# Three tiles of the first expert, gathered from what seven of nine chunks have ranked, worked on while the last chunk is ranked

**Trace summary.** One profiled execution on the slowest core, in us unless ns is written; L12 is line 12 of the kernel. 1 busy time (PEld: TensorE's weight loads), 2 busy tenths in 40 slices (PEclk: granted clock), 3 DMA queues, 4 the chain that ended last, 5 costly groups with the idle time before them and its releaser, 6 DMA issues.

```text
span 1098.4 us, 22493 instructions
## 1 busy us (share of the span) xinstructions
PE 1048.2 (95%) x6189; PEld 871.6 (79%) x6190; DVE 583.3 (53%) x1185; ACT 394.6 (36%) x725; POOL 247.1 (22%) x452
## 2 busy tenths in 40 slices
PE   5799999999999999999982999999999999999997
PEld 4688888888888888888872888888888888888886
DVE  6866767767676767677644433424333342342521
ACT  3443434433344334443330433323333332332521
POOL 2463211202121212212023112221221222122211
PEclk9899999999999999999995999999999999999999
DMA  7541242212222222222002444313323232232110
GB/s 234 186 150 59 68 76 76 67 62 62 76 77 67 53 71 76 77 71 55 20 30 66 145 153 142 127 51 112 124 96 124 78 134 67 76 124 85 32 40 30
DMA packets 43574, 96.71 MB, mean 88 GB/s; under 512 B 10254, under 2 KB 10382, under 8 KB 43536
## 3 DMA queue, kind: packets, MB, share of 16 engines
q1 hardware_dynamic: 32192, 75.51, 21.9%
q0 software_dynamic: 9248, 20.70, 5.9%
q10 hardware_dynamic: 2096, 0.04, 0.1%
HBM read 76.66 MB, written 20.60 MB: 89 GB/s over the span
## 4 chain that ended last, share of the span: by engine, by line
PE 93%; DVE 3%; DMA 2%; issue 1%; ACT 1%; POOLq 0%; ACTq 0%; POOL 0%; DVEq 0%
PE Y_ps L408 38%; PE H_ps L408 37%; PE T L400 6%; PE S_ps L455 3%; PE X_ps L400 3%; PE X_ps L465 3%; PE S_ps L400 2%; PE L_ps L492 1%; DVE wx L682 1%; DMA stage<-in_moe_w_out 0%; DMA wg<-in_moe_w_output_gate 0%; DMA prob<-x_rows,slot_rec 0%; DVE cen L727 0%; DVE nmax_h L714 0%; DMA route_table<-rec,posi 0%
## 5 line engine op out<-in xcount | busy, mean ns | idle before, releaser
L408 PE MATMUL Y_ps<-wx,dh 128*128 (+1 forms) x1216 | 386.0, 399 | 1.9 <-DVE dl L682 1.9
L408 PE MATMUL H_ps<-wx,xh 128*128 (+1 forms) x1216 | 335.0, 397 | 3.5 <-DVE xl L682 2.1
L408 PEld LDWEIGHTS H_ps<-wx,xh 128*128 128x128 f32 x1216 | 224.3, 190 | 47.1 <-issue 2.7
L408 PEld LDWEIGHTS Y_ps<-wx,dh 128*128 128x128 f32 x1216 | 220.2, 188 | 48.7 <-issue 7.5
L408 PE MATMUL Y_ps<-wx,dl 128*128 (+1 forms) x608 | 237.6, 391 | 0.0
L408 PE MATMUL H_ps<-wx,xl 128*128 (+1 forms) x608 | 188.1, 391 | 0.0
L682 DVE TENSOR_TENSOR wx<-stage,wx (+1 forms) x63 | 76.5, 1224 | 131.3 <-ACT wx L635 130.7
L408 PEld LDWEIGHTS H_ps<-wx,xl 128*128 128x128 f32 x608 | 114.7, 189 | 24.4
L408 PEld LDWEIGHTS Y_ps<-wx,dl 128*128 128x128 f32 x608 | 114.1, 188 | 24.9
L682 DVE TENSOR_TENSOR dl<-X_ps,dh 128x512 fp32r<-128x512 f32 x76 | 52.0, 684 | 77.3 <-ACT dh L554 77.3
L714 DVE TENSOR_REDUCE nmax_h<-H_ps 128x1 f32<-128x1024 f32 x36 | 44.1, 1224 | 89.9 <-PE H_ps L408 89.9
(11 more groups left out here) (178 smaller groups left out, 1292.9 us busy)
## 6 DMA issues: line engine op xcount, KB each, us to landing
stage<-in_experts SPq DMA_DIRECT2D x64, 512.0 KB, 3.2
stage<-in_q SPq DMA_DIRECT2D x36, 256.0 KB, 2.8
stage<-in_k SPq DMA_DIRECT2D x72, 128.0 KB, 3.1
stage<-in_v SPq DMA_DIRECT2D x36, 256.0 KB, 3.2
x_rows<-x SPq DMA_DIRECT2D x36, 256.0 KB, 2.0
stage<-in_moe_w_out SPq DMA_DIRECT2D x4, 512.0 KB, 3.9
stage<-in_moe_w_in SPq DMA_DIRECT2D x3, 512.0 KB, 8.2
slot_rec<-route_table POOLq DMA_DIRECT2D x40, 2.0 KB, 2.6
```

Of the source, the lines that this page charges most:

```text
L408: i = pe.matmul(acc[:, c0:c0 + HALF], x[:, kk, :], w(part, kk * cols + c0), start=first and x is hi and part == 0, stop=last and x is lo)
```

**Starting point.**

| | before |
|---|---|
| time, median of 3 runs | 1101.42 us (1099.52 to 1102.16) |
| time of the profiled execution | 1100.04 us |
| its span | 1098.4 us |
| granted TensorE clock, mean | 0.986 |
| PE matmul busy | 1048.2 us (95%) |
| DVE busy | 583.3 us (53%) |
| ACT busy | 394.6 us (36%) |
| POOL busy | 247.1 us (22%) |
| DMA moved | 96.71 MB |

**Computes.**

```python
# q, k, v: 8 x 8 x 576 x 64
attn = softmax(q_c @ k_c.T / 8)                       # per chunk of 64
x = (attn @ v_c) -> (4608, 512)
h = x @ w_in                                          # 512 x 1024
solu = h * softmax(h)
x = layernorm(solu) * g_ln @ w_out                    # 1024 x 512
logits = x @ w_gate                                   # 8 experts
e_idx = argmax(logits, axis=1)
gate_w = softmax(logits)[e_idx]
eom = sigmoid(x @ w_output_gate)
for e in range(8):                                    # w1: 512 x 1024, w2: 1024 x 512
    mask = e_idx == e
    out[mask] = gate_w[mask] * eom[mask, e] * (relu(x[mask] @ w1[e]) @ w2[e])
```

**Patch.** The first three slots (`EARLY`) are no longer read from the slot table. Their records are the first three blocks of 128 in the first expert's list; they are loaded after the seventh chunk's records are in `route_table`, and their rows are gathered by POOL during the last unit and after it (`gather_known`). `complete` counts how many of these three tiles are full by then (`skip`), and the table begins at slot 2 (`TABLED`) with what is left. The last two steps of the first stage are replaced by a `tail` on PE, ACT and DVE, in which the last products of the dense block, the first layer of slot 0, the last logits, the ranking, the slot table and slots 0 to 2 are interleaved by hand. The loads of the next expert's first six weight pieces wait for `i_act` alone, not for the whole table. The rows in `x_rows` are shifted by one, so that the zero row is row 0.

```diff
-SLOTS = -(-((TOK + NE * (P - 1)) // P) // 4) * 4
+EARLY = 3
+TABLED = 2
+KNOWN = NCH - 2
+EARLY = 3
+TABLED = 2
+KNOWN = NCH - 2
+SLOTS = -(-((TOK + NE * (P - 1)) // P + EARLY) // 4) * 4
...
+        xg_second = stage[:, 1, 0, :]
...
-            for c, u in [(NCH - 1, u) for u in range(UN)] + [(NCH, 0), (NCH, 1)]:
-                peeled(c, u)
-
-        def slot_steps(eng, step):
-
-
-            def first(c, u):
-                step(c, u, lambda k: 4 * c + u + k >= 0)
-            for c, u in [(-1, 3)] + [(0, u) for u in range(4)]:
-                first(c, u)
+            for u in range(UN):
+                peeled(NCH - 1, u)
+
+        def slot_steps(eng, step, begin):
+
+
+            for u in range(begin, 4):
+                step(0, u, lambda k: u + k >= 0)
...
+            sp.sem_inc(raw_in, PIECES * 16)
+            sp.wait_ge(tx_tp, 2)
+            sp.wait_ge(act_set, 1)
+            for i in range(RING - 2):
+                load_raw(RING + i, first_raw[i])
+            for i in range(RING - 2):
+                sp.wait_ge(first_raw[i], 16)
+                sp.sem_inc(raw_in, 16)
             sp.wait_ge(slots_set, 1)
-            sp.sem_inc(raw_in, PIECES * 16)
-            last = slot_steps(sp, slot)
+            for i in range(RING - 2, RING):
+                sp.wait_ge(raw_in, (RING + i) * 16)
+                load_raw(RING + i, raw_in)
+            last = slot_steps(sp, slot, TABLED)
...
-            rank(NCH)
-
-
-            pe.wait_ge(slots_set, 1)
+
+            def outputs(unit, b):
+
+                transposed(T1, [x2[b][:, kk * P:(kk + 1) * P] for kk in range(KD)], ident[:, :]).then_inc(x2_tp, 1)
+
+            def gathered(x):
+
+                transposed(S_ps, [x[:, kk * P:(kk + 1) * P] for kk in range(KD)], ident[:, :]).then_inc(tx_tp, 1)
+
+            def hidden(s):
+
+                for T, ev, tp, f0 in ((X_ps, h0_ev, g0_tp, 0), (T1, h1_ev, g1_tp, HALF)):
+                    pe.wait_ge(ev, s + 1)
+                    transposed(T, [hs[:, f0 + i * P:f0 + (i + 1) * P] for i in range(4)], ident[:, :]).then_inc(tp, 1)
+
+            def known(layer):
+                return lambda part, c0: wts(0, part, layer, c0, HALF)
+
+            def tail():
+
+                pe.wait_ge(x2_ev, NT - 1)
+                pe.wait_ge(dl0_ev, NT); pe.wait_ge(dl1_ev, NT)
+                pe.wait_ge(x2T_ev, NT - 2)
+                outputs(NT - 2, 0)
+                for kk in range(KF):
+                    if kk == 5:
+                        pe.wait_ge(xg_in[0], 16)
+                        pe.wait_ge(ssub, NT)
+                        gathered(xg[0])
+                    i = products(Y_ps, (dh, dl), DM, lambda part, c0: wts(1, part, 1, c0, HALF), kk, kk == 0, kk == KF - 1)
+                i.then_inc(mm2_done, 1)
+
+                pe.wait_ge(split, PIECES)
+                pe.wait_ge(tx_lo, 1)
+                pe.wait_ge(he_done, NT)
+
+                def first_layer(kk):
+                    return products(H_ps, (xh, xl), FF, known(0), kk, kk == 0, kk == KD - 1)
+                first_layer(0)
+                pe.wait_ge(x2_ev, NT)
+                pe.wait_ge(x2T_ev, NT - 1)
+                outputs(NT - 1, 1)
+                first_layer(1)
+                logits(NCH)
+                first_layer(2)
+                pe.wait_ge(lt_ev, NCH)
+                pe.transpose(LG, lt, ident[:, :]).then_inc(lg_tp, 1)
+                first_layer(3).then_inc(m1, 1)
+                pe.wait_ge(xg_in[1], 16)
+                gathered(xg_second)
+                rank(NCH)
+                hidden(0)
+            tail()
...
+                    if isinstance(s, int) and s < EARLY:
+                        w = known(0)
+                    else:
+                        if isinstance(s, int) and s == EARLY:
+                            pe.wait_ge(slots_set, 1)
+                        at = pe.value_load(i_buf[0:1, bass.ds(s - TABLED, 1)], min_val=0, max_val=NE - 1)
+                        pe.wait_ge(split, at * PIECES + KD)
+                        w = weights(at, 0)
                     pe.wait_ge(tx_lo, s + 1)
...
-            gates(NCH)
+
+            def rows(s):
+
+                act.wait_ge(tx_tp, s + 1)
+                copy(xh[:, :, :], quad(S_ps), tx_hi)
+
+            def relu(s):
+
+                act.wait_ge(m1, s + 1)
+                act.activation(hs[:, 0:HALF], H_ps[:, 0:HALF], ACT.Relu).then_inc(h0_ev, 1)
+
+            def hidden(s):
+
+                at_least(act, mm2_done, NT + s)
+                act.wait_ge(g0_tp, s + 1)
+                copy(dh[:, 0:4, :], quad(X_ps), g0_hi)
+                act.wait_ge(g1_tp, s + 1)
+                copy(dh[:, 4:8, :], quad(T1), g1_hi)
+
+            def scaled(c, u, has):
+                s = c * 4 + u
+                act.wait_ge(mm2_done, NT + s)
+                act.wait_ge(rec_in[(u + 3) % 4], uses(c, u - 1, 4) * 16)
+                if has(-3):
+                    act.wait_ge(out_st[(u + 1) % 4], uses(c, u - 3, 4) * 16)
+                else:
+                    act.wait_ge(st_x2[(u + 1) % 2], 16 * NT // 2)
+                act.activation(yb[(u + 1) % 2][:, :], Y_ps[:, :], ACT.Copy,
+                               scale=slot_rec[(u + 3) % 4][:, 2:3].bitcast(f32)).then_inc(y_ev, 1)
+
+            def tail():
+
+                dh_parts(NT)
+                act.wait_ge(mm1_done, NT)
+                rows(0)
+                act.wait_ge(mm2_done, NT)
+                act.wait_ge(xs_done, NT)
+                act.wait_ge(st_x2[1], (NT // 2 - 1) * 16)
+                act.wait_ge(x2_tp, NT - 2)
+                act.activation(x2[1][:, :], Y_ps[:, :], ACT.Copy, scale=xscale[:, 0:1]).then_inc(x2_ev, 1)
+                act.wait_ge(lt_done, NCH)
+                copy(lt, LT, lt_ev)
+                gate_exp(NCH)
+                relu(0)
+                gate_out(NCH)
+                rows(1)
+
+                hidden(0)
+                relu(1)
+                rows(2)
+                scaled(0, 1, lambda k: 1 + k >= 0)
+            tail()
...
+            def complete():
+
+                dve.wait_ge(rt_rec, KNOWN)
+                dve.tensor_scalar(skip_i[:, :], r_cnt[0:1, 0, 0:1], float(EARLY * P), None, ALU.min).then_inc(skip_d, 1)
+                dve.wait_ge(skip_d, 1)
+                dve.tensor_scalar(skip_i[:, :], skip_i[:, :], 7, None, ALU.arith_shift_right).then_inc(skip_d, 1)
+                dve.wait_ge(skip_d, 2)
+                dve.tensor_copy(skip[:, :], skip_i[:, :]).then_inc(skip_d, 1)
...
+            dve.wait_ge(mm2_done, NT - 1)
+            dve.wait_ge(dh1_ev, NT)
+            less(dl[:, 4:8, :], quad(T1), dh[:, 4:8, :], dl1_ev)
+            dve.wait_ge(dh0_ev, NT)
+            less(dl[:, 0:4, :], quad(X_ps), dh[:, 0:4, :], dl0_ev)
+            outputs(NT - 2)
+            dve.wait_ge(mm1_done, NT)
+            rows(0)
+            outputs(NT - 1)
+            choices(NCH)
+            relu(0)
+            rows(1)
             places(NCH)
...
+            dve.wait_ge(skip_d, 3)
+            link(dve.scalar_tensor_tensor(tiles[:, 0:1], tiles[:, 0:1], float(EARLY - TABLED), skip[:, :], ALU.add, ALU.subtract))
+            dve.tensor_scalar(act1[:, 1:], tiles[:, 1:], 0.5, None, ALU.is_gt)
             dve.tensor_scalar(gap, tiles, -1.0, float(NT), ALU.mult, ALU.add)
+            dve.tensor_scalar(skip1, skip[:, :], float(TABLED - EARLY), None, ALU.add)
+            link(dve.memset(act1[:, 0:1], 0.0))
+            link(dve.tensor_tensor_scan(rank, act1, zero, 0.0, ALU.add, ALU.add))
+            link(dve.tensor_tensor(acts, over(rank, NE), s_j[:, 0:NE, :], ALU.is_lt))
+            link(dve.tensor_reduce(ranks, acts, AX.X, ALU.add))
+            dve.tensor_scalar(i_act[:, :], ranks, float(NE - 1), None, ALU.min).then_inc(act_set, 1)
+            hidden(0)
+
             link(dve.tensor_tensor_scan(ends, tiles, zero, 0.0, ALU.add, ALU.add))
-
             link(dve.tensor_tensor(past, s_j[:, :, :], over(ends, SLOTS), ALU.is_ge))
             link(dve.tensor_tensor(wide1, past, over(gap, SLOTS), ALU.mult))
             link(dve.tensor_reduce(base, wide1, AX.X, ALU.add))
-
+            dve.scalar_tensor_tensor(near, past[:, :, 0], 0.5, skip1.to_broadcast([1, SLOTS]), ALU.is_lt, ALU.mult)
             link(dve.tensor_tensor(base, base, s_j[:, :, 0], ALU.add))
-            dve.tensor_scalar(i_base[:, :], base, float(P), None, ALU.mult).then_inc(bases_set, 1)
-
-            dve.tensor_scalar(i_last[:, :], ends[:, NE - 1:], float(3 - 8), None, ALU.add)
-
-            dve.tensor_scalar(act1[:, 1:], tiles[:, 1:], 0.5, None, ALU.is_gt)
-            link(dve.memset(act1[:, 0:1], 0.0))
+            link(dve.tensor_tensor(near, near, base, ALU.add))
+            dve.tensor_scalar(i_base[:, :], near, float(P), None, ALU.mult).then_inc(bases_set, 1)
+            relu(1)
+            rows(2)
+
+            link(dve.tensor_scalar(i_last[:, :], ends[:, NE - 1:], float(TABLED + 3 - 8), None, ALU.add))
...
+                if isinstance(s, int) and s == NT - 1:
```

(126 more changed lines are left out.)

7 lines of the change are left out of this document (1 added, 6 removed).

**Estimate beforehand.** PE was taken to bound the kernel nearly throughout, except before slot 0; 20.4 us of waits plus 2.2 us of slow clock gave 22.6, small waits netting out, so 1101.4 - 22.5 gave 1079.0 us, range 1075.5 to 1085.

**Outcome.** Change in run time: -1.4%.

The changed kernel takes 1085.14 us (median, 1083.54 to 1085.41) against 1100.95 us for the kernel before: a ratio of 0.9855, interval 0.9841 to 0.9869, or 15.8 us less. The forecast was 1079.0 us with a range of 1075.5 to 1085; the median lies 0.1 us above its upper end, and the saving is 15.8 us of the 22.5 that were forecast. The profiled execution took 1083.54 us, its span is 1081.9 us.

What follows compares the result with a forecast made beforehand.

Steps and rivals of the forecast that it cites:

- PE idles between the dense block and the first slot, some 20 us, and the three tiles fill it: Between the last dense product and slot 0, PE waits 16.6, 1.7 and 2.1 us, 20.4 together; three early tiles' layers fill it.
- The slow clock at slot 0's first layer costs 2.2 us: Slot 0's first layer runs at the low granted clock, 7.97 us against 5.73 for slot 1's: 2.2 us more.
- The gather of slot 3 lands 13.7 us behind the last places, just before PE is ready for it: Slot 3's old chain takes 13.7 us, landing near 18.7 us after slot 0's first layer; PE has work for near 20.
- Small waits that vanish pay for new ones, net nothing: Vanishing small waits between the dense tail's pieces should roughly pay for new short waits for DVE in slots 0 to 2.
- Slower only if a tile is not full: Only two of three early tiles full, so four more slots of 12.2 us run: 1128 us; chance of slower 0.04.

**Why the prediction was right in its direction and 6 us too low.**

The forecast was 1079.0 us, a saving of 22.5; the measured time is 1085.1 us.

- **PE idles between the dense block and the first slot, some 20 us, and the three tiles fill it.** Right. In the kernel before, PE waits 16.6 us for the first gather and 3.8 us for choices and split rows. With the change the first gather and the choices are waited for no more, the split rows for 0.2 us, and 40 slots run as before. With two early tiles in place of three (and the weight loads moved out of the way) the kernel took 1089.9 us against 1078.5: PE waited 10.4 us for the gather and 1.3 us for the table.
- **The slow clock at slot 0's first layer costs 2.2 us.** Right, and a little small, since the four transposes ahead of the layer were slow too (1.10 us in place of 0.44). With 60 products of no use on PE during the gap, the kernel before took 1097.9 us instead of 1100.5, and in an execution of 1097.25 us that layer took 5.78 us at a granted clock of 1.00, the 2.4 GHz level, in place of 7.97 us. In the kernel before PE stood still from 579.3 to 595.9 us; the clock had fallen to 0.50, the 1.2 GHz level, by 580 us and was back at 1.00 only from 604 us on.
- **The gather of slot 3 lands 13.7 us behind the last places, just before PE is ready for it.** This is the step that failed, and it is the main cause of the missing gain. PE came to it 20 us after the end of slot 0's first layer, as forecast, and the places ended 4.6 us after it (forecast: 5). But the chain took 20.8 us instead of 13.7: the last records landed after 6.64 us (2.10 before), slot 3's records took 3.8 us until the gather could start (2.2 before), and the gathered rows landed after 4.66 us (3.38 before). PE stood still for 5.5 us, and the transposes and the layer behind took 1.12 and 6.59 us at the lowered clock (0.55 from 605 to 610 us), against 0.44 and some 5.5 us at full clock: 7.3 us together, where 6.7 were measured between this kernel and the one with the loads moved. The 13.7 us had been read where the DMA engines had next to nothing else to do during the sends (0 to 1 GB/s, a share of 0.02 at most, from 580 to 590 us). The change itself asks for 3 MB of weights at this point of the chain (348 GB/s from 595 to 600 us), and the prediction had not put the two beside each other.
- **That these loads are the cause is shown from both sides.** With them moved behind slot 3's rows and nothing else changed, the kernel took 1078.5 us, the records landed in 2.40 us, and the whole chain took 13.7 us. With 3 MB of weight loads put into the kernel before when its last places are known (4.3 us ahead of the last send; in the changed kernel it is 0.9), it took 1107.0 us instead of 1100.7, its records landed after 7.96 us, and the chain took 20.8 us. With 1 MB of the 3 left at its moment in the changed kernel it was 1080.6 us.
- The Trainium skill, "DMA: Bandwidth & Descriptors", section "Issuing engines are not separate DMA queues", says that transfers started by different engines run on the same 16 DMA engines and interleave. The traces agree: SP's loads delayed POOL's records by 4.5 us, though the two use different queues.
- **Small waits that vanish pay for new ones, net nothing.** This came out nearly right by luck, and with it the agreement of 1078.5 us with the forecast of 1079.0. With the loads out of the way PE's waits at the transition fell from 24.1 to 2.5 us and the slow stretch of 2.9 us (7.97 - 5.73 for the layer, 1.10 - 0.44 for the transposes) went too: 24.5 us. The last scatter is issued 2.95 us after its wait instead of 0.51, which takes 2.4 us back: 22.1 us, and 22.0 was measured (1100.5 to 1078.5). The forecast had counted 22.6 us; it lacked 1.9 us of small waits and slow transposes on the one side and the 2.4 us at the end on the other, and the two nearly cancel.
- **Slower only if a tile is not full.** It did not come to that: both kernels have 40 output scatters, and the split of weight pieces is taken up again at the same slot.

**What to carry to other kernels.**

A latency read in an idle stretch holds only as long as the stretch stays idle. When a change moves bulk loads as well as a short chain of small dependent transfers, look at the DMA share that the changed kernel will have in the stretch where the chain runs, not at that of the kernel before, and let the bulk wait until the chain's last transfer has landed if its user can bear it; here that was worth 6.7 us, and at most 0.3 us of new waiting came with it. Count the cover in PE work against the chain (here 20 us against 13.7 or 20.8), and take the slow clock into the account of every wait that is removed.

**What the runs showed of the hardware that was not expected.**

- Small transfers can be held up while the DMA engines are far from full. With one 512 KB piece in flight at a time, a DMA share of 0.58 and 106 GB/s from 590 to 595 us, the last 128 records landed after 6.20 us, against 6.64 with six pieces together and 2.40 with none; with two pieces (1 MB) it was 5.61 us. The piece itself took 6.8 us to land, the next one 3.8. The DMA engines moved nothing from 595.2 us on, and the records landed only at 597.6. The execution with one piece was the slowest of four, the one with two pieces a typical one. The delay is not in proportion to the bytes, and how it arises is open.
- Once per kernel near its end, POOL issues an output scatter some 2.4 us late without a wait that the profile shows. It was the fifth from the end in the kernel before, the third with two early tiles, and the last with three, where it lengthens the kernel. 12 or 40 more instructions earlier in POOL's program did not move it: 2.95 us of issue each time.
- The Trainium skill, "Runtime: NRT & Kernel Launch", section "Instruction fetch mechanics", says that instructions come in blocks of 256 and that a taken branch out of the fetched blocks stalls the engine. Moving POOL's later instructions by 12 and by 40 places neither confirms nor excludes it as the cause of the late scatter; no run made a shift as large as a block, and the profile's instruction queues moved nothing in the 8 us before that scatter.
- A filled gap does not always keep the clock up. With 60 products of no use in it, the clock was at 0.50 from 581 to 583 us in both profiled executions although PE was full, and at 1.00 from 585 to 595. One execution (1100.7 us, median 1097.9) then ran slot 0's first layer in 8.57 us at 0.53, another in 5.78 us at 1.00, behind nearly the same waits of PE (1.3 and 1.9 us, and 1.2 and 1.7).
